# Moving the scaling of expert results from VectorE to ScalarE in a mixture-of-experts kernel

### Which function is being tuned?

```python
def _moe2_ref(x, w_gate, w_output_gate, w1, w2):     # N=1536, D=512, E=8, F=1024
    logits = x @ w_gate
    e_idx = np.argmax(logits, axis=1)
    ...
    gate_w = probs[np.arange(N), e_idx]
    eom = 1.0 / (1.0 + np.exp(-(x @ w_output_gate)))
    for e in range(E):
        mask = e_idx == e
        h = np.maximum(x[mask] @ w1[e], 0.0)
        ye = h @ w2[e]
        out[mask] = gate_w[mask, None] * eom[mask, e, None] * ye
```

### What was edited?

ScalarE scales the results of the ordinary tiles in place of VectorE, as the last work of each tile, behind the weight pieces. It waits for the scales before its tile loop, and the loop takes two tiles a turn instead of one, since the two output buffers have a semaphore each.

```diff
@@ ScalarE
             nt = act.value_load(ends_i[0:1, E - 1:E], min_val=MINT, max_val=MAXT)
-            with act.Fori(0, LOOPT) as t:
-                with act.If(nt > t):
+            act.wait_ge(scales_ok, 1)
+            with act.Fori(0, LOOPT // 2) as i:
+                for p in range(2):
+                    t = 2 * i + p
+                    with act.If(nt > t):
                         flag = act.value_load(split_i[0:1, bass.ds(t, 1)], min_val=0, max_val=1)
                         e = act.value_load(exp_i[0:1, bass.ds(t, 1)], min_val=0, max_val=E - 1)
                         with act.If(flag > 0):
                             act.wait_ge(e_down, t + EARLY)
...
                         hidden_hi(1, t + EARLY)
                         with act.If(flag > 0):
                             for n in range(4, PIECES):
                                 split_piece(e + 1, n)
+                        act.wait_ge(tile_out[p], 16 * (i + 1))
+                        act.wait_ge(e_down, t + EARLY + 1)
+                        nc.scalar.activation(y2[:, p, :], bank[DOWN][:, :], ACT.Copy,
+                                             scale=slot_scale[:, bass.ds(t, 1)]).then_inc(e_y, 1)
@@ VectorE
                             for n in (2, 3, 4):
                                 split_piece(e + 1, n)
-                        dve.wait_ge(tile_out[p % 2], 16 * (2 * i + p // 2 + 1))
-                        result(p % 2, t + EARLY, slot_scale[:, t:t + 1] if first else slot_scale[:, bass.ds(t, 1)])
                         with dve.If(flag > 0):
                             for n in (5, 6, 7):
                                 split_piece(e + 1, n)
```

More of the change, by code:

```diff
@@ new lines, in _ @@
+            with act.Fori(0, LOOPT // 2) as i:
+                for p in range(2):
+                    t = 2 * i + p
+                    with act.If(nt > t):
+                        flag = act.value_load(split_i[0:1, bass.ds(t, 1)], min_val=0, max_val=1)
+                        e = act.value_load(exp_i[0:1, bass.ds(t, 1)], min_val=0, max_val=E - 1)
+                        with act.If(flag > 0):
+                            act.wait_ge(e_down, t + EARLY)
+                            for n in (0, 1):
+                                split_piece(e + 1, n)
+                        relu_half(t + EARLY)
+                        with act.If(flag > 0):
+                            split_piece(e + 1, 2)
+                        hidden_hi(0, t + EARLY)
+                        with act.If(flag > 0):
+                            split_piece(e + 1, 3)
+                        rows_hi(t + EARLY + 1)
+                        hidden_hi(1, t + EARLY)
+                        with act.If(flag > 0):
+                            for n in range(4, PIECES):
+                                split_piece(e + 1, n)
+                        act.wait_ge(tile_out[p], 16 * (i + 1))
+                        act.wait_ge(e_down, t + EARLY + 1)
+                        nc.scalar.activation(y2[:, p, :], bank[DOWN][:, :], ACT.Copy,
+                                             scale=slot_scale[:, bass.ds(t, 1)]).then_inc(e_y, 1)
```

### Where does the old version spend its time?

One profiled execution on the slowest core, in us unless ns is written; L12 is line 12 of the kernel. 1 busy time (PEld: TensorE's weight loads), 2 busy tenths in 40 slices (PEclk: granted clock), 3 DMA queues, 4 the chain that ended last, 5 costly groups with the idle time before them and its releaser, 6 DMA issues.

```text
span 528.3 us, 8868 instructions
## 1 busy us (share of the span) xinstructions
PE 515.8 (98%) x2980; PEld 426.1 (81%) x2981; DVE 276.4 (52%) x459; ACT 202.2 (38%) x329; POOL 72.9 (14%) x80
## 2 busy tenths in 40 slices
PE   8999999999999999999999999999999999999994
PEld 8887888888878888887888887878888888778883
DVE  7777444443422222254566465836574849882331
ACT  1445443433422222253343353127273638752120
POOL 8860000000000000000000200311212232221000
PEclk9999999999999999999999999999999999999998
DMA  8973323221200000271232426243756647931000
GB/s 328 406 289 101 120 83 117 79 80 64 97 1 0 2 0 1 93 266 40 81 119 83 156 84 236 65 153 128 261 161 230 219 182 243 351 147 27 20 20 2
DMA packets 27220, 67.85 MB, mean 128 GB/s; under 512 B 3312, under 2 KB 3312, under 8 KB 27188
## 3 DMA queue, kind: packets, MB, share of 16 engines
q1 hardware_dynamic: 24404, 59.30, 32.4%
q0 software_dynamic: 2640, 7.61, 4.1%
q10 hardware_dynamic: 144, 0.52, 0.2%
HBM read 59.02 MB, written 9.44 MB: 130 GB/s over the span
## 4 chain that ended last, share of the span: by engine, by line
PE 95%; DVE 1%; issue 1%; DVEq 1%; POOL 0%; ACT 0%; POOLq 0%
PE bank L1154 25%; PE bank L1239 25%; PE bank L1332 17%; PE bank L1319 15%; PE bank L1128 5%; PE bank L1139 3%; PE bank L1202 2%; PE bank L1192 1%; PE bank L1266 1%; PE bank L1214 1%; PE bank L1165 1%; DVE wexp L1092 1%; DVE h2T L966 0%; DVEq L1092 0%; DVEq L1101 0%
## 5 line engine op out<-in xcount | busy, mean ns | idle before, releaser
L1154 PE MATMUL bank<-x,win 128*128 128x512 f32 x576 | 139.3, 392 | 0.0
L1239 PE MATMUL bank<-wout,hsplit 128*128 128x512 f32 x576 | 137.4, 389 | 0.0
L1239 PEld LDWEIGHTS bank<-wout,hsplit 128*128 128x128 f32 x576 | 108.1, 188 | 22.4
L1154 PEld LDWEIGHTS bank<-x,win 128*128 128x128 f32 x576 | 107.3, 188 | 22.6 <-issue 0.3
L1332 PE MATMUL bank<-wexp,h2T 128*128 (+1 forms) x384 | 96.4, 399 | 2.3 <-DVE h2T L966 2.3
L1319 PE MATMUL bank<-wexp,xsT 128*128 (+1 forms) x384 | 94.9, 395 | 0.7 <-DVE xsT L905 0.7
L1319 PEld LDWEIGHTS bank<-wexp,xsT 128*128 128x128 f32 x384 | 70.6, 188 | 15.0 <-DVE xsT L905 1.1
L1332 PEld LDWEIGHTS bank<-wexp,h2T 128*128 128x128 f32 x384 | 69.8, 188 | 15.5 <-issue 2.7
L920 DVE TENSOR_TENSOR hsplit<-sq_h,hsplit 128x512 fp32r<-128x512 f32 x48 | 33.3, 693 | 79.0 <-ACT hsplit L624 78.8
L624 ACT CAST hsplit<-sq_h 128x512 fp32r<-128x512 f32 x48 | 29.8, 621 | 87.8 <-PE bank L1239 81.8
L915 DVE TENSOR_TENSOR sq_h<-bank,relu_h 128x512 f32<-128x512 f32 x48 | 33.1, 690 | 57.5 <-ACT relu_h L615 57.5
(11 more groups left out here) (183 smaller groups left out, 387.8 us busy)
## 6 DMA issues: line engine op xcount, KB each, us to landing
raw_e<-in_moe_w SPq DMA_DIRECT2D x64, 512.0 KB, 4.6
kv_n<-in_kv_rows SPq DMA_DIRECT2D x12, 512.0 KB, 7.0
qk_t<-in_qk_cols SPq DMA_DIRECT2D x11, 512.0 KB, 6.7
raw_in<-in_moe_w_in SPq DMA_DIRECT2D x16, 256.0 KB, 2.9
raw_out<-in_moe_w_out SPq DMA_DIRECT2D x16, 256.0 KB, 2.6
x_rows<-y_sb SPq DMA_DIRECT2D x12, 256.0 KB, 2.7
x_early<-y_sb SPq DMA_DIRECT2D x8, 256.0 KB, 2.9
qk_t<-in_qk_cols ACTq DMA_DIRECT2D x1, 512.0 KB, 3.4
```

The source lines that it names most:

```text
L1154: last = nc.tensor.matmul(bank[kt % 2][:, :], win[:, kt, a, j, :], x[:, blk, c, j, :], start=(j == 0 and (a, c) == THREE[0]), stop=(j == J ...
L1239: last = nc.tensor.matmul(bank[4 + r][:, :], hsplit[:, kt % 2, a, r * P:(r + 1) * P], wout[:, kt, c, :], start=(kt == 0 and (a, c) == THRE ...
```

### What were the times without the change?

| | |
|---|---|
| time, median of 3 | 530.94 us (530.9 to 531.03) |
| time of the profiled execution | 530.03 us |
| its span | 528.3 us |
| granted TensorE clock, mean | 0.997 |
| PE busy | 515.8 us (98%) |
| DVE (VectorE) busy | 276.4 us (52%) |
| ACT (ScalarE) busy | 202.2 us (38%) |
| L975, VectorE's scaling of ordinary tiles | 14 times, 751 ns each |
| L598, ScalarE's weight pieces | 48 times, 1050 ns each |
| L1092, VectorE's weight pieces | 48 times, 1219 ns each |

### What did the forecast say?

The prediction took TensorE as the bound and summed 3.6 us (four tiles) + 1.3 us (loop start) - 0.15 us (last scaling) = 4.7 us slower, giving 535.6 us, range 532.0 to 538.5.

### What happened to the run time?

Change in run time: +0.55%.

The changed kernel takes 533.85 us (532.8 to 534.26) against 530.92 us of the kernel before: 2.93 us more, a ratio of 1.0055 with a 95% interval of 1.0042 to 1.0068. Slower was forecast, 535.6 us, and the time lies inside the range of 532.0 to 538.5.

What follows compares the result with a forecast made beforehand.

Steps and rivals of the forecast that it cites:

- ScalarE's first weight piece would come about 1.6 us later than before, and the ReLU 1.1 us later: In six tiles with weight pieces: register reads delay ScalarE about 1.6 us; 0.48 us idle leaves the ReLU about 1.1 late.
- TensorE would lose 0.9 us in each of the four tiles with pieces that had no wait before: In the four weight-piece tiles without an old wait: transposes needing the ReLU come about 0.9 us later, about 3.6 us together.
- In the two tiles that had waited 1.1 us for VectorE, gain and loss would cancel: In two tiles waiting for VectorE's second transposed half: about 0.75 us gain each, eaten by the late ReLU, about 0 net.
- The loop's start would cost 1.3 us: At ScalarE's loop start: entry and register reads, about 1.5 us, follow the wait for scales; transposes move about 1.3 us.
- The last scaling would be 0.15 us shorter: At the kernel's end: the last scaling takes about 0.60 us on ScalarE against 0.75 us on VectorE, saving 0.15 us.
- Tiles without pieces would not change: In ordinary tiles without weight pieces: they have slack, so the change should not alter their time.
- The strongest way to the other side: ScalarE's register reads hide under the scaling; only VectorE's 1.5 us and the last 0.15 us count: 529.3 us; faster 0.1.

### Why was the prediction right?

The main cause is the order of ScalarE's own stream. Moving the scaling to the end of a tile put the register reads of the next tile behind the wait for the down product, and the ReLU that TensorE needs came 1.1 us later in a tile with weight pieces. With the reads of five of these six tiles put ahead of the scaling, and nothing else changed, the kernel took 530.94 us instead of 533.85 us. With the wait for the scales taken out of the loop's start as well it took 529.18 us, less than the 530.93 us before the change.

- *ScalarE's first weight piece would come about 1.6 us later than before, and the ReLU 1.1 us later.* Right: counted from the start of the next upward product, the piece began after 2.10 us (362.12 - 360.02) instead of 0.43 us (358.07 - 357.64), so 1.67 us later, and the ReLU after 4.00 us (364.02 - 360.02) instead of 2.92 us (360.56 - 357.64), so 1.08 us later. The estimate came from VectorE, which before the change read the same two values behind the same wait and began its first piece 1.96 us after the scaling began in the first of these tiles (1.92 to 2.66 us in the four without an old wait).
- *TensorE would lose 0.9 us in each of the four tiles with pieces that had no wait before.* Mis-sized: 0.71 us each. The transposes behind the ReLU began only 0.56 us later (after 4.64 us instead of 4.08 us), so there were 0.52 us of slack, not 0.2 us; another 0.15 us was lost behind them in the same tile.
- *In the two tiles that had waited 1.1 us for VectorE, gain and loss would cancel.* This is the term of the sum that was off most: they became 0.44 and 0.66 us shorter. Two things were missed. VectorE gained more than the 0.75 us of its scaling, since it had also stood idle for 0.24 us ahead of it: with the reads moved and the start mended as well, its half came 1.00 us earlier in the second of these tiles, where TensorE did not wait for the ReLU. And the late ReLU was set off against the gain, as if it came on top of the whole old wait. The new wait comes earlier in the same tile, so that TensorE, already late, no longer meets what is left of the old one: in the changed kernel that tile takes 13.01 us, just what the first tile with pieces takes, which never had the old wait. Two waits in a row on one engine do not add up; the earlier one covers the later one. The other tile takes 13.23 us, since it stands at the head of a turn, where the loop's own branch is in front of the reads: the first read starts 0.45 us after the scaling began instead of 0.22 us.
- *The loop's start would cost 1.3 us.* Right, with luck in its parts: 1.40 us in the trace. Entering the loop and reading the registers was put at 1.5 us, with no row for it, and took 1.77 us (from 349.36 us, when the scales were ready, to the ReLU at 351.13 us). In return the transposes began 0.05 us after the ReLU ended, where the estimate left 0.25 us. With the wait for the scales put directly ahead of the scaling the kernel took 531.85 us, 1.5 us less by the ratios to the kernel before.
- *The last scaling would be 0.15 us shorter.* About half: it took 0.69 us, not 0.60 us, where VectorE's took 0.75 us, and the last scatter started 1.65 us after the end of the last down product instead of 1.73 us, 0.08 us sooner.
- *Tiles without pieces would not change.* Right: with the scaling in place ScalarE still waited 1.88 us for TensorE before the ReLU of such a tile.

The forecast of 4.7 us came out as 2.9 us by the medians and 3.1 us by the trace: 0.75 us less from the four tiles, 1.1 us less from the two, with the other two terms off by 0.1 us each. The strongest way to the other side, reads that hide and a kernel at 529.3 us, is near what the kernel takes once the reads of five tiles and the wait for the scales are moved: 529.18 us. That the numbers agree so well is in part luck. The forecast had 0.75 us from each of the two tiles that had waited; they gave 0.52 us and 1.00 us.

That a longer ScalarE loop body was not the cause is shown by the kernel before with nothing changed but ScalarE's loop, now two tiles a turn: it took 530.89 us.

### What carries over to other kernels?

Work moved to an idle engine is priced by where it stands in that engine's stream, more than by its length: a wait near the end of a loop body also holds back the register reads behind it. Here they held back the weight pieces by 1.16 us, while the scaling itself, 0.69 us, cost TensorE nothing where the reads stood ahead of it. The engine that is rid of the work gains its wait ahead of the work too, here 0.24 us on top of 0.75 us. Read the next turn's registers ahead of the last wait of this one, and put a one-time wait directly ahead of the first instruction that needs it, not ahead of the loop. That ScalarE was idle for 62% of the span said nothing on whether it could take the work: "issue" as the releaser, with the engine's sequencer in the chain, is how such a cost shows.

### What did the runs show of the hardware?

The sequencer did not read on while the scaling waited. Operations of ScalarE's sequencer in both kernels (duration ns min/median/max, first and last start us; `EVENT_SEMAPHORE` stands at the line of the wait for the down product): before,

```profile
L695 ACTq TENSOR_LOAD <-split_i x14: 273/280/293, 344.7 to 504.0; - x14
```

and after, with that wait (L716), the register operation behind it and the scaling,

```profile
L698 ACTq TENSOR_LOAD <-split_i x14: 275/282/298, 349.7 to 512.7; - x14
L716 ACTq EVENT_SEMAPHORE  x14: 17/17/17, 360.2 to 524.6; - x14
L717 ACTq ALU_OP  x14: 35/35/35, 360.3 to 524.7; - x14
L717 ACT ACTIVATE y<-bank,slot_scale x14: 687/691/692, 360.4 to 524.8; 128x512 f32<-128x512 f32 x14
```

A read is equally long in both, 0.28 us. Before, the last tile's flag was read at 504.0 us, about 4 us ahead of the end of the down product of the tile before it; after, at 512.7 us, 0.2 us after the scaling ahead of it began. The instruction of the wait starts at 360.2 us, where the first of these products ends (360.20 us); the register operation for the address of the scale follows at 360.27 us, the scaling at 360.37 us and the first read at 360.59 us. So the wait was spent in the sequencer itself, and all that stands behind it was held back. With the reads put ahead of this wait they ran at 355.7 and 356.3 us, while the product still ran. The section "Sequencer Loop" of the Trainium skill's page "Perfetto Trace Analysis" says that the sequencer pushes an engine instruction into a queue, where it waits for its semaphores, and starts executing a control instruction itself. The trace agrees in that the reads ran beside the scaling (from 360.59 us, the scaling ran to 361.06 us). Whether the reads would run ahead if the waits stood on the scaling itself, with no wait instruction or register operation between, was not tried.

The scaling took 691 ns on ScalarE where the ReLU of the same shape, also out of PSUM, took 599 ns in the kernel before. The Trainium skill's page "ScalarE: Activation LUTs", section "What ACT_TABLE_LOAD costs", says that a per-partition operand given by address adds about 93 ns to such an instruction; the 92 ns here agree.

The profiled execution of the changed kernel began the upward product of the first ordinary tile 0.98 us later than that of the kernel before (345.75 against 344.77 us), ahead of all changed code. This does not go with the change: of the profiles of the six kernels measured, that of the kernel with the wait for the scales moved began it at 344.80 us, and the other three at 345.74 to 345.84 us, among them the kernel before with ScalarE's loop alone, whose time is that of the kernel before. In the profile of the changed kernel the delay comes with two waits of TensorE for VectorE in the attention, of 0.9 and 1.0 us; in that of the loop alone these two waits are absent. So it is left out of the sums, and what sets it stays open.
